# Weight sets prepared ahead of and behind the attention loop, and a split second product, in a kernel of attention, a dense layer and a mixture of experts

## The chip, the cores and the metric

The kernel runs on one core of a Trainium2 chip. The metric is the device time of one launch, in microseconds. The median before the change is 1552.59 us over three runs (1546.21 to 1553.19). The core's engines are TensorE (PE, with its weight loads as PEld), VectorE (DVE), ScalarE (ACT), GpSimd (POOL) and SyncE (SP, which here only issues DMAs).

## The reference

Three computations follow one another, all in float32: linear attention with a feature map (8 batches, 8 heads, 576 positions, 64 wide), a dense layer whose first part is a product of two projections, and a mixture of 8 experts of which each token takes one.

```python
def phi(x):
    proj = np.einsum('bhsd,df->bhsf', x, w_phi)
    proj = proj - np.max(np.abs(proj), axis=-1, keepdims=True)
    return np.concatenate([np.exp(proj), np.exp(-proj)], axis=-1)
q_p, k_p = phi(q), phi(k)
kv = np.einsum('bhsf,bhsd->bhfd', k_p, v)
num = np.einsum('bhsf,bhfd->bhsd', q_p, kv)
den = np.einsum('bhsf,bhf->bhs', q_p, np.sum(k_p, axis=2))[..., None] + 1e-06
x = num / den                                   # 4608 tokens x 512
x = ((x @ w1) * (x @ w2)) @ w3 @ w_out          # 512 -> 1024 -> 1024 -> 512
logits = x @ w_gate                             # 8 experts
expert_idx, gate_w = argmax(logits), the softmax at it
out[mask] = gate_w * (np.maximum(x[mask] @ e_w1[e], 0) @ e_w2[e])   # for each expert e
```

## The kernel before

Every product of float32 is made of three matmuls (`split3`, L186): both factors are split into a high part, rounded by ACT, and a low part, the difference, by POOL or DVE; high x high, high x low and low x high are added in PSUM.

**Stage 1.** The opening multiplies w3 by w_out, eight products (`w34_product`, j = 0 to 7; the last inside the first pair), so that the dense layer needs only one more product. Then 32 pairs of heads run, as batch b = 0 to 7 and c = 0 to 3: the first batch and the last are written out, the others are a loop (`pairs`, L445). In a pair POOL splits keys and queries (`split_kq`, L195; `q_low`, L475), PE makes the features, ACT the exponentials and the copies of the transposed queries (`qexp`, L709, with the copy in L718), DVE the maxima.

Beside the pairs runs a second job: the weights of the dense layer are prepared for a product with seven block products instead of eight (Strassen's, in Winograd's form). A *set* (the changed code says *unit*) holds, for 128 + 128 columns of w1 and w2, seven pieces: four as loaded (A11, A12, A22 and one more) and combinations of them, each with high and low part, 1.8 MB. One set is made per batch: SP loads the raw pieces, DVE makes four sums (`weight_sum`, L828), ACT seven high parts (`weights_high`, L727), POOL seven low parts (`weights_low`, L614), and SP stores the set in DRAM. The first of them is made in the opening. In the last batch, SP loads the first four sets into their slots (`load_slot`, L238), and before them the x of block 0 with its reciprocals (`load_x0`, 12 DMAs), from which POOL and ACT make the seven pieces of x.

**Stage 2, the blocks.** Nine blocks of 512 tokens, i = 0 to 8, of which 1 to 7 are a loop (`turns`). A block has eight columns j, one set each. The sets share five slots: SLOT_OF = (1, 0, 2, 4, 1, 3, 2, 4), and sets 1 and 5 stay (RESIDENT); the six others are loaded again in every block, as soon as the set ahead of them in the slot has been used (`slot_after`, L235). In a column PE makes the block products P1, P5, P4 of the column before, P6, P2, P3 and P7, six matmuls of 256 columns each. ACT copies out P1 and P5 (L310, L312) and U2 = P1 + P4 + P6 (L318); DVE makes the sums c11 (L326), c12 (L334) and c22 (L337) and multiplies the two halves (`product_t1`, L1698; `product_t2`, L1706). P5 of the next column waits for c12, P4 for c22, P2 for c11. The result of a column, 128 x 512, is split again (`high` by ACT, L1504; `low` by DVE, L1692) and goes, two columns later (LAG = 2), into the *second product* x2 (12 matmuls of 512 columns: four quarters of 128 tokens by three).

While block i runs, DVE computes the router's logits of block i - 1, 32 reductions (L1723), as many per column as LOGITS_AT says, then its choices (column 5), gates (column 6), places and slots (at the block's end). ACT evicts x2 in the first column of the next block (L1510), once the buffer of four row quarters is free (`x2_free`, given by SP when the stores have landed, `rows_landed`, L1225). SP, in order in a block: the next x, two reciprocal rows, set 4, two more reciprocal rows, sets 2 to 3 and so on:

```python
slot_after(i, 6, 2)
slot_after(i, 7, 3)
...
if has_before(i):
    store_block(i - 1)        # rows of block i - 1; waits for its gates
if more:
    slot_after(i, 2, 6)
if has_before(i):
    rows_landed(i - 1)
if more:
    slot_after(i, 3, 7)
```

POOL prepares the next block's x (multiplications L1344, combinations L348 to L362, low parts L373) and scatters the ids of the tokens sorted by expert (`scatter_ids`, L1353).

**Behind the blocks** the logits of block 8 come from PE (`router`), the first three tiles of expert 0 are gathered ahead (`first_gather`, L1367, tiles of 128 tokens; 0 to 2 by the ids that POOL reads back, L1430), a table of ids is made, and a loop over tiles runs the experts to the end.

## Time and profile before

| what | value |
|---|---|
| median of three runs | 1552.59 us (1546.21 to 1553.19) |
| the profiled execution | 1543.83 us, span 1542.1 us |
| PE busy | 1474.8 us (96%) |
| DVE, ACT, POOL busy | 1121.0, 775.6, 695.5 us |
| mean granted clock of TensorE | 0.987 |
| HBM traffic | 228.0 MB read, 67.6 written |

The span is the time from the first instruction to the last in one profiled execution. Busy shares over the whole span hide the stages, so the rows further down are taken by stage: attention up to about 444 us, block 0 from there to 516, blocks 1 to 7 to 979, the last block and the start of the experts to 1084. An arrow `<-` in brackets names what ended an engine's wait.

### The profile page before, as it was taken

The page shows a single profiled execution, that of the slowest core. Times are in us where ns is not written, and L with a number is a line of the kernel's source. Part 1 is how long each engine was busy: PE and PEld are TensorE (multiplying, and loading weights), DVE is VectorE, ACT ScalarE, POOL GpSimd, SP SyncE. Part 2 cuts the span into 40 slices and gives each one's busy share as a digit, 9 for nine tenths or more (in the row PEclk, how much of TensorE's full clock was granted, in tenths as well). Part 3 has the DMA queues.
Part 4 walks back from the last instruction along what each step waited for, and adds up shares of the span by engine and source line. Part 5 has one row for each costly group of instructions (what it writes and reads, how often), then busy time and mean ns, then how long its engine had stood idle before and what let it go on. Part 6 is the DMA issues. An engine that isn't in the chain of part 4 may idle for free.

```text
span 1542.1 us, 35175 instructions
## 1 busy us (share of the span) xinstructions
PE 1474.8 (96%) x9346; PEld 1329.2 (86%) x9347; DVE 1121.0 (73%) x2279; ACT 775.6 (50%) x1838; POOL 695.5 (45%) x808
## 2 busy tenths in 40 slices
PE   9999999999799999999999999996999999999998
PEld 8999999999798989888889988995888877888887
DVE  5688888888653687796877879684777777777553
ACT  4678778777651332323222232333556665766451
POOL 2587777877752524333444333404233333333322
PEclk9999999999999999999999999997999999999999
DMA  6375455455948659788697976754567767775442
GB/s 225 115 161 157 149 169 165 108 152 154 297 150 305 224 179 257 187 230 183 214 212 224 234 184 217 188 189 132 165 206 233 238 201 231 225 243 189 141 141 70
DMA packets 136531, 294.73 MB, mean 191 GB/s; under 512 B 54832, under 2 KB 85296, under 8 KB 132258
## 3 DMA queue, kind: packets, MB, share of 16 engines
q1 hardware_dynamic: 128578, 273.42, 60.4%
q0 software_dynamic: 7904, 20.69, 4.2%
q8 instruction: 26, 0.43, 0.1%
q14 instruction: 23, 0.19, 0.0%
HBM read 227.99 MB, written 67.64 MB: 192 GB/s over the span
## 4 chain that ended last, share of the span: by engine, by line
PE 59%; DMA 11%; issue 10%; DVE 10%; ACT 4%; SPq 3%; POOL 2%; DVEq 0%; ACTq 0%; POOLq 0%
PE bank L186 52%; PE bank L951 5%; DMA h_scratch<-xsf 4%; DMA kqraw<-kq 3%; DMA big<-w_scratch 2%; DVE wphisf L1723 2%; PE bank L963 2%; DVE absmax L864 1%; DVE arena L1723 1%; ACT big L1504 1%; DMA xsf<-rows_scratch,ids 1%; SPq L1316 1%; POOL big L479 1%; DMA arena<-we 1%; ACT big L716 1%
## 5 line engine op out<-in xcount | busy, mean ns | idle before, releaser
L186 PE MATMUL bank<-big,xs 128*128 (+1 forms) x2196 | 504.6, 391 | 2.9 <-issue 1.8
L186 PEld LDWEIGHTS bank<-big,xs 128*128 128x128 f32 x2196 | 412.9, 189 | 90.4 <-issue 5.1
L186 PEld LDWEIGHTS bank<-xs,big 128*128 128x128 f32 x3024 | 373.4, 193 | 34.0 <-DVE evict L334 12.1
L186 PE MATMUL bank<-xs,big 128*128 128x256 f32 x3024 | 382.4, 286 | 19.6 <-DVE evict L334 9.6
L186 PE MATMUL bank<-big 128*128 128x512 f32 (+1 forms) x1632 | 335.8, 349 | 15.5 <-POOL big L479 14.3
L186 PEld LDWEIGHTS bank<-big 128*128 128x128 f32 (+1 forms) x1632 | 251.9, 165 | 48.3 <-POOL big L479 16.1
L951 PE MATMUL bank<-bigf 128*128 128x66 f32 (+1 forms) x1152 | 149.4, 271 | 0.0
L373 POOL TENSOR_TENSOR xs<-arena,xs 128x512 fp32r<-128x512 f32 x56 | 79.1, 1451 | 149.9 <-ACT xs L367 149.9
L951 PEld LDWEIGHTS bank<-bigf 128*128 128x128 f32 x1152 | 144.1, 193 | 0.3
L200 POOL TENSOR_TENSOR kqs<-kqraw,kqs 128x256 fp32r<-128x256 f32 (+1 forms) x160 | 137.8, 861 | 12.8
L699 ACT ACTIVATE bigf<-arena 128x256 f32<-128x256 f32 (+1 forms) x320 | 110.3, 398 | 61.7 <-DVE arena L876 55.5
L186 PE MATMUL bank<-wphis,kqs 128*128 128x256 f32 x864 | 131.6, 291 | 0.2
L310 ACT COPY evict<-bank 128x256 f32<-128x256 f32 x72 | 27.1, 376 | 207.5 <-PE bank L186 207.5
L864 DVE TENSOR_REDUCE absmax<-bank 128x4 f32<-128x512 f32 (+1 forms) x160 | 100.6, 629 | 32.8 <-PE bank L186 32.2
L1344 POOL TENSOR_TENSOR arena<-arena,rin 128x512 f32<-128x512 f32 x32 | 50.0, 1580 | 160.0 <-DMA rin<-rec_scratch 127.6
L876 DVE TENSOR_TENSOR arena<-bank,absmax 128x512 f32<-128x512 f32 (+1 forms) x160 | 102.2, 639 | 18.0
L186 PEld LDWEIGHTS bank<-wphis,kqs 128*128 128x128 f32 x864 | 111.9, 190 | 1.5 <-DVE arena L876 1.1
L1723 DVE CUSTOM_DVE_ANT_0 wphisf<-arena 128x512 f32<-128x512 f32 x128 | 108.5, 848 | 0.1
L1723 DVE CUSTOM_DVE_ANT_0 arena<-arena 128x512 f32<-128x512 f32 x128 | 104.1, 813 | 0.0
L1426 POOL DMA_INDIRECT out<-xsf,ids x40 | 70.7, 1768 | 70.2 <-DVE xsf L1856 60.6
L1887 DVE TENSOR_TENSOR big<-arena,big (+1 forms) x28 | 64.0, 2290 | 44.1 <-ACT big L1057 44.1
L479 POOL TENSOR_TENSOR big<-qeraw,big 128x768 fp32r<-128x768 f32 x32 | 59.5, 1858 | 78.7 <-DMA kqraw<-kq 78.7
(227 smaller groups left out, 1876.4 us busy)
## 6 DMA issues: line engine op xcount, KB each, us to landing
big<-w_scratch SPq DMA_DIRECT2D x56, 1792.0 KB, 9.5
arena<-we SPq DMA_DIRECT2D x32, 1024.0 KB, 6.0
arena<-h_scratch SPq DMA_DIRECT2D x156, 128.0 KB
h_scratch<-xsf SPq DMA_DIRECT2D x38, 512.0 KB
kqraw<-kq SPq DMA_DIRECT2D x32, 576.0 KB, 4.0
w_scratch<-big SPq DMA_DIRECT2D x8, 1792.0 KB, 7.2
rows_scratch<-arena SPq DMA_DIRECT2D x36, 256.5 KB, 6.4
xT_scratch<-arena SPq DMA_DIRECT2D x32, 288.0 KB
```

Of the source, the lines that this page charges most:

```text
L186: ins = nc.tensor.matmul(out, left[a], right[b], start=first and n == 0, stop=last and n == 2, **more)
L200: pool.tensor_tensor(m["kqs"][:, 1, u, cols], m["kqraw"][:, u, cols], m["kqs"][:, 0, u, cols].bitcast(F32), ALU.subtract).then_inc(m["kq_l ...
L373: pool.tensor_tensor(x_views(m["xs"][:, 1])[1][n], x[n], x_views(m["xs"][:, 0])[1][n].bitcast(F32), ALU.subtract).then_inc(m["x_lo"], 1)
L479: eng.tensor_tensor(qes[:, 1, :, cols], qeraw[:, :, cols], qes[:, 0, :, cols].bitcast(F32), ALU.subtract).then_inc(qlo_done[n], 1)
L699: last = act.activation(ke[:, s, rows[0]:rows[-1] + 1], pm[:, rows[0]:rows[-1] + 1, 0], ACT.Exp, scale=1.0 - 2.0 * s)
L864: dve.tensor_reduce(absmax[:, bank, 0:n], proj_ps[bank][:, 0:2 * n * P].rearrange("p (t a f) -> p t a f", t=n, a=2), AX.X, ALU.max, apply_ ...
L876: dve.tensor_tensor(pm[:, rows[0]:rows[-1] + 1], proj_ps[bank][:, 0:2 * n * P].rearrange("p (t a f) -> p t a f", t=n, a=2), absmax[:, bank ...
L951: last = pe.matmul(kv_ps[:, s, cols[0]:cols[1]], ke[:, s, r], v[:, u, slots[0]:slots[1]].rearrange("p t d -> p (t d)"), start=r == 0 and s ...
L1344: pool.tensor_tensor(raw[c], raw[c], rin[:, c % 2].rearrange("p (t n) -> p t n", t=2), ALU.mult).then_inc(x_norm, 1)
L1426: pool.indirect_dma_start(t["out"], bass.IndirectOffsetOnAxis(m["ids"][:, 0:1], 0), ysb, None, bounds_check=N - 1, oob_is_err=False).then_ ...
L1723: dve.tensor_tensor_reduce(products[e % 2], x2[:, q, 0:DM], m["wgrows"][:, e * DM:(e + 1) * DM], 1.0, 0.0, ALU.mult, ALU.add, lg[:, n:n + ...
L1887: dve.tensor_tensor(ring[:, 1, ds(at, CW)], ahead[:, ds(slot, CW)], ring[:, 0, ds(at, CW)].bitcast(F32), ALU.subtract).then_inc(w_lo, 1)
```

## The change

- **Weight sets.** The loop over pairs no longer prepares any. The opening makes sets 0 to 3 (AHEAD = 4), staged in slots 3, 4, 3, 4 and stored in DRAM, the last of them staying where it is; block 0 makes sets 4 to 7 in its columns 1 to 5, both sums and low parts on DVE, and SP loads and stores around them (`first_turn`). Slots 0 to 2 are loaded in the last batch, one per pair.
- **x of block 0** is loaded two batches earlier (LATE = 5), its work on POOL and ACT is spread over eleven pairs, and three batches instead of one are written out behind the loop.
- **A column on DVE**: c12 and c22 come ahead of the low part; t2, then the logits, (2, 2, 6, 6, 6, 5, 5, 0) per column, choices in column 6 and gates in column 7, behind t2.
- **SP's order in a block**: set 6 goes ahead of the row stores, and `rows_landed` behind set 7's load.
- **The last block** has shares of its own (4, 4, 8, 8, 8), choices in column 4, gates, places and slots in column 5. The padding of the first expert's slots is fixed in two steps, for its first tile and for the three; ids and gathers follow one by one.
- **The second product** of two columns back is split: quarters 0 and 1 between P6 and P2, quarters 2 and 3 behind P7, in columns 2 to 6.

The diff, cut to its core:

```diff
-LOGITS_AT = (2, 2, 7, 7, 7, 7, 0, 0)
+LOGITS_AT = (2, 2, 6, 6, 6, 5, 5, 0)
+LAST_LOGITS_AT = (4, 4, 8, 8, 8, 0, 0, 0)
+AHEAD = 4
+STAGED = (3, 4, 3, 4)
+STORED = (0, 1, 2, 3, 4, 6, 7)
+XQ = FC + BQ - 1
...
+def store_unit(sp, m, j):
+
+    sp.wait_ge(m["wc_lo"], NP * j + NP)
+    slot = STAGED[j] if j < AHEAD else SLOT_OF[j]
+    sp.dma_start(m["wsets"][j].rearrange("p (s n) -> p s n", s=2), m["slots_f"][slot]
+                 ).then_inc(m["wc_out"][STORED.index(j) % 2], 16)
+
...
+def unit_sums(dve, m, j):
+
+    _, plain = unit_slot(m, j)
+    raw = [plain[:, k] for k in range(NP)]
+    dve.wait_ge(m["wc_in"][j % 2], 16 * (j // 2) + 16)
+    dve.tensor_tensor(raw[S1], raw[S3], raw[A22], ALU.add).then_inc(m["wc_sum"], 1)
+    dve.tensor_tensor(raw[S3], raw[A11], raw[S3], ALU.subtract).then_inc(m["wc_sum"], 1)
...
+def unit_high(act, m, j):
+
+    split, plain = unit_slot(m, j)
+    act.wait_ge(m["wc_in"][j % 2], 16 * (j // 2) + 16)
+    for k in range(NP):
+        if k >= S3:
+            act.wait_ge(m["wc_sum"], 4 * j + {S3: 2, S1: 2, S2: 3, S4: 4}[k])
+        act.copy(split[:, 0, k], plain[:, k]).then_inc(m["wc_hi"], 1)
+
+def unit_low(eng, m, j):
+
+    split, plain = unit_slot(m, j)
+    eng.wait_ge(m["wc_sum"], 4 * j + 4)
+    for k in range(NP):
+        eng.wait_ge(m["wc_hi"], NP * j + k + 1)
+        eng.tensor_tensor(split[:, 1, k], plain[:, k], split[:, 0, k].bitcast(F32), ALU.subtract).then_inc(m["wc_lo"], 1)
...
+        LATE = LAST - 2
...
-                if c == 1:
-                    sp.wait_ge(wc_lo, NP * b + NP)
-                    sp.dma_start(m["wsets"][ds(b, 1)].rearrange("a p (s n) -> p (a s) n", s=2), m["slots_f"][SLOT_OF[3]]
-                                 ).then_inc(wc_out, 16)
-                    if not at_end(b):
-                        load_wraw(b + 1)
-                if at_end(b):
-                    if c == 0:
-                        sp.wait_ge(rec_out, 32)
-                        sp.wait_ge(lists, 32 + 32 * BQ)
-                        for k in range(DC):
-                            load_x0(k)
-                    if c == 1:
-                        sp.wait_ge(wc_out, 16 * (FC - 1))
-                        load_slot(sp, m, 0)
-                        load_slot(sp, m, 1)
-                    if c == 2:
-                        load_slot(sp, m, 2)
-                    if c == 3:
-                        sp.wait_ge(wc_out, 16 * FC)
-                        load_slot(sp, m, 3)
+                if late_step(b, c) == 0:
+                    sp.wait_ge(rec_out, 32)
+                    sp.wait_ge(lists, 32 + 32 * BQ)
+                    for k in range(DC):
+                        load_x0(k)
+                if at_end(b) and c < AHEAD - 1:
+                    stored(sp, m, c)
+                    load_slot(sp, m, c)
...
             load_kq(0)
+            load_unit(sp, m, t, 0)
             load_w3(3)
+            load_unit(sp, m, t, 1)
             sp.wait_ge(masks_set, 2)
             load_v(0, 0)
-            load_wraw(0)
+            load_w3(4)
             sp.dma_start(m["wgate"][:], t["w_gate"]).then_inc(small, 16)
-            for j in range(4, FC):
-                load_w3(j)
+            load_w3(5)
+            store_unit(sp, m, 0)
+            load_w3(6)
+            stored(sp, m, 0)
+            load_unit(sp, m, t, 2)
+            store_unit(sp, m, 1)
+            load_w3(7)
             load_v(0, 1)
             load_kq(1)
+            stored(sp, m, 1)
+            load_unit(sp, m, t, 3)
+            store_unit(sp, m, 2)
+            store_unit(sp, m, 3)
...
+            for j in range(AHEAD):
+                unit_low(pool, m, j)
...
-                if j >= OPEN - 2:
-                    for k in ((0, 1, 2, 3), (4, 5, 6))[j - OPEN + 2]:
-                        weights_high(0, k)
+                if j in (0, 1, 3, 5):
+                    unit_high(act, m, (0, 1, 3, 5).index(j))
...
+            unit_sums(dve, m, 0)
             for j in range(OPEN):
                 if j + 2 < FC:
                     w3_low(j + 2)
                 w34_low(j)
-                if j == OPEN - 3:
-                    for k in range(4):
-                        weight_sum(0, k)
+                if j in (1, 3, 5):
+                    unit_sums(dve, m, (0, 1, 3, 5).index(j))
...
+            def first_turn():
+                load_unit(sp, m, t, 5)
+                sp.wait_ge(x_lo, NP)
+                load_x(sp, m, 1)
+                sp.wait_ge(p_mm[3], 1)
+                load_unit(sp, m, t, 4)
...
+                sp.wait_ge(m["rec_done"], B)
+                store_rec(sp, m, B - 1)
+                sp.wait_ge(p_mm[3], 3)
+                load_unit(sp, m, t, 6)
+                sp.dma_start(m["wgrows"], t["w_gateT"].to_broadcast([P, E * DM])).then_inc(wg_in, 16)
+                store_unit(sp, m, 4)
+                sp.wait_ge(p_mm[3], 4)
+                stored(sp, m, 3)
+                load_unit(sp, m, t, 7)
...
+                slot_after(0, 0, 4)
+                store_unit(sp, m, 6)
+                store_unit(sp, m, 7)
+                stored(sp, m, 6)
+                slot_after(0, 2, 6)
+                stored(sp, m, 7)
+                slot_after(0, 3, 7)
...
-                if has_before(i):
-                    store_block(i - 1)
                 if more:
                     slot_after(i, 2, 6)
-                if has_before(i):
-                    rows_landed(i - 1)
+                store_block(i - 1)
                 if more:
                     slot_after(i, 3, 7)
-                else:
+                rows_landed(i - 1)
+                if not more:
...
+            first_ids(0, 1)
             pool.wait_ge(ids0_set, 1)
             pool.wait_ge(rows_out, 16 * BQ * (NB - 2))
             pool.wait_ge(x_lo, NP * NB)
             first_gather(0)
             scatter_ids(NB - 2)
+            first_ids(1, FIRST)
+            pool.wait_ge(ids0_set, 2)
+            pool.wait_ge(rows_out, 16 * BQ * (NB - 1))
+            pool.wait_ge(gate_set, 1)
+            pool.wait_ge(xtr_mm, 1)
+            first_gather(1)
...
             pool.dma_start(idrows, m["idtab"][0:3 * P * P, :].rearrange("(r p n) o -> p r (n o)", r=3, p=P)
                            ).then_inc(idr_in, 16)
-            for g in range(1, FIRST):
-                pool.wait_ge(gate_set if g == 1 else gate_saved, g)
-                pool.wait_ge(xtr_mm, g)
-                first_gather(g)
-                if g == 1:
-                    first_weights_low(2)
...
+            pool.wait_ge(gate_saved, 2)
+            pool.wait_ge(xtr_mm, 2)
+            first_gather(2)
...
-                    if j == 6 and has_before(i):
+                    if j == (5 if not more else 7) and has_before(i):
                         exponents(i - 1)
                     if j >= 1:
                         high(i, j - 1)
+                    if not has_before(i) and 2 <= j < 6:
+                        if j == 3:
+                            act.wait_ge(m["num_done"], 4 * PAIRS)
+                        act.wait_ge(p_mm[3], (1, 1, 3, 4)[j - 2])
+                        if j == 5:
+                            stored(act, m, 3)
+                        unit_high(act, m, j + 2)
...
+                        sums_c12_c22(dve, m, i, j)
                     if j >= 1:
                         low(i, j - 1)
-                    if j == 6 and has_before(i):
+                    product_t2(i, j)
+                    if not has_before(i):
+                        if 2 <= j < 6:
+                            unit_low(dve, m, j + 2)
+                        if 1 <= j < 5:
+                            unit_sums(dve, m, j + 3)
+                        continue
+                    if j == 0 and not more:
+                        pad_to(1, 0)
+                    if j == 0:
+                        dve.wait_ge(wg_in, 16)
+                    share = LOGITS_AT if more else LAST_LOGITS_AT
+                    logits(i - 1, sum(share[:j]), share[j])
+                    if j == (6 if more else 4):
+                        dve.wait_ge(lg_done, BQ * E * i + 2)
+                        choices(i - 1)
+                    if j == (7 if more else 5):
                         gates(i - 1)
-                    if has_before(i) or j > 0:
-                        sums_c12_c22(dve, m, i, j)
-                    product_t2(i, j)
-                    if j == 0 and not more:
-                        pad_first()
+                    if j == 5 and not more:
+                        places(i - 1)
+                        slots(i - 1)
                     if j == 6 and not more:
                         first_weights(0)
-                    if has_before(i):
-                        if j == 0:
-                            dve.wait_ge(wg_in, 16)
-                        logits(i - 1, sum(LOGITS_AT[:j]), LOGITS_AT[j])
-                    if j == 5 and has_before(i):
-                        dve.wait_ge(lg_done, BQ * E * i + 2)
-                        choices(i - 1)
...
+                    pad_to(FIRST, 1)
                     first_weights(1)
                     rows_low(0)
-
-            def pad_first():
-
-                pad = m["pad"][:]
-                dve.wait_ge(cnt8_mm, 1)
-                dve.tensor_scalar(pad[:, 0:1], cnt8_ps[:, 0:1], -1.0, float(FIRST * P), ALU.mult, ALU.add
+                    first_weights(2)
...
+                    if j == FC - 1 or q == BQ - 1:
+                        last.then_inc(x2_mm, 1)
...
+                        if LAG <= j < FC - 1:
+                            x2_product(i, j - LAG, range(2))
                         if j == 1 and not more:
                             pe.wait_ge(cnt8_sb, 1)
+                        if j == 6 and not more:
+                            pe.wait_ge(slots_done, i)
...
+                    if j == 5 and not more:
+                        places(i - 1)
                     if LAG <= j < FC - 1:
-                        x2_product(i, j - LAG, range(BQ))
+                        x2_product(i, j - LAG, range(2, BQ))
```

The next rows show how the order of PE's matmuls changes at the end of block 0 (columns 5 to 7). `bank<-xs,big` with 256 columns are block products, `bank<-big` with 512 columns the second product. Before:

```order
L186 MATMUL bank<-xs,big 128x256 x42
L186 MATMUL bank<-big 128x512 x12
L186 MATMUL bank<-xs,big 128x256 x42
L186 MATMUL bank<-big 128x512 x6
L186 MATMUL bank<-xs,big 128x256 x6
L186 MATMUL bank<-big 128x512 x30
L1184 UNCONDITIONAL_BRANCH
```

And now, in the changed kernel (`split3` is at L196 there):

```order
L196 MATMUL bank<-xs,big 128x256 x24
L196 MATMUL bank<-big 128x512 x6
L196 MATMUL bank<-xs,big 128x256 x18
L196 MATMUL bank<-big 128x512 x6
L196 MATMUL bank<-xs,big 128x256 x42
L196 MATMUL bank<-big 128x512 x6
L196 MATMUL bank<-xs,big 128x256 x6
L196 MATMUL bank<-big 128x512 x30
L1215 UNCONDITIONAL_BRANCH
```

Twelve matmuls of the second product in one piece behind P7 have become six ahead of P2 and six behind P7; column 7 is as it was.

SP's queue at the end of a block of the loop: `rows_scratch<-arena` is a store of 128 token rows, `big<-w_scratch` the load of a set, an ISA row a wait on a semaphore or its increment. Before, the last of four stores and then sets 6 and 7:

```order
L1233 DMA rows_scratch<-arena 128x513
L1237 REGISTER_ALU
L240 DMA big<-w_scratch 128x2x1792
L1226 ISA
L1237 REGISTER_ALU
L240 DMA big<-w_scratch 128x2x1792
```

And now:

```order
L1264 DMA rows_scratch<-arena 128x513
L1268 REGISTER_ALU
L257 DMA big<-w_scratch 128x2x1792
L1257 ISA
L1215 REGISTER_ALU
L1215 COMPARE_AND_BRANCH
```

The load of set 6 has moved from behind the stores to ahead of them, and the wait for the stores (ISA at L1226, now L1257) from between the two loads to behind set 7.

POOL behind the last block: `id_scratch` holds the ids by place, `ids0` those of the first three tiles, `rows_scratch,ids` is a gather. Before:

```order
L1430 DMA ids0f<-id_scratch 128x1 x3
L1432 CAST ids<-ids0f 128x3
L1368 DMA arena<-rows_scratch,ids 128x513
L1357 DMA id_scratch<-rq,slot 49152x1 x4
L1438 DMA wphisf<-id_scratch 128x3x128
L1368 DMA xsf<-rows_scratch,ids 128x513
L1062 TENSOR_TENSOR big<-arena,big 128x2048 x2
L1448 IOTA arena 128x288
L1450 IOTA arena 128x128
L1368 DMA xsf<-rows_scratch,ids 128x513
```

And now:

```order
L1485 DMA ids0f<-id_scratch 128x1
L1487 CAST ids<-ids0f 128x1
L1422 DMA arena<-rows_scratch,ids 128x513
L1411 DMA id_scratch<-rq,slot 49152x1 x4
L1485 DMA ids0f<-id_scratch 128x1 x2
L1487 CAST ids<-ids0f 128x2
L1422 DMA xsf<-rows_scratch,ids 128x513
L1501 IOTA evict_56 128x288
L1503 IOTA evict_56 128x128
L1505 DMA wphisf<-id_scratch 128x3x128
L1422 DMA xsf<-rows_scratch,ids 128x513
L1093 TENSOR_TENSOR big<-arena,big 128x2048
```

The ids are read in two steps, the gathers stand ahead of the low parts of the experts' weights (128x2048), of which POOL now makes one instead of two.

## Rows read from the trace of the kernel before

**Rows 1.** Windows by stage: window us, PE, PEld, DVE, ACT, POOL busy, clock, DMA, GB/s.

```profile
54.00:390.00 336.00, 319.96 (x2687) 311.77 (x2685) 286.28 (x458) 265.04 (x746) 254.82 (x348) 1.00 0.54 155
390.00:444.00 54.00, 44.60 (x346) 43.90 (x346) 33.08 (x54) 35.39 (x96) 40.41 (x48) 0.91 0.73 240
444.00:516.00 72.00, 68.32 (x457) 62.55 (x456) 27.72 (x54) 19.81 (x47) 26.33 (x19) 0.98 0.73 263
516.00:979.00 463.00, 447.07 (x3051) 411.84 (x3050) 367.67 (x917) 135.25 (x308) 182.04 (x130) 1.00 0.80 210
1043.00:1084.00 41.00, 28.31 (x132) 24.07 (x130) 19.13 (x40) 14.36 (x23) 14.36 (x9) 0.75 0.44 129
```

**Rows 2.** Waits of PE in attention: waiting line <- releaser: us, times, longest.

```profile
PE bank L186 <- POOL big L479: 14.3, 9, 5.0
PE bank L963 <- ACT qeraw L718: 9.8, 14, 0.8
```

**Rows 3.** Instructions by line: operation, count | busy, mean ns | idle before, releasers.

```profile
L186 PE MATMUL bank<-xs,big 128*128 128x256 f32 x3024 | 382.4, 286 | 19.6 <-DVE evict L334 9.6 <-DMA big<-w_scratch 5.4 <-DVE abf L1698 2.9
L733 ACT CAST big<-arena 128x256 fp32r<-128x256 f32 x32 | 13.0, 416 | 0.0
L616 POOL TENSOR_TENSOR big<-arena,big 128x256 fp32r<-128x256 f32 x32 | 24.4, 782 | 21.0 <-ACT big L733 21.0
```

**Rows 4.** Timeline of PE, end of attention: start us, us, line [idle before <- releaser].

```profile
406.54 1.71 PE L186 MATMUL bank<-big 128*66 128x288 f32 x6 [5.05 <-POOL big L479]
424.10 1.00 PE L186 MATMUL bank<-big 128*66 128x288 f32 x6 [3.94 <-POOL big L479]
```

**Rows 5.** Timeline of PE behind the last block.

```profile
1046.16 3.60 PE L2041 MATMUL bank<-ident,arena 128*128 128x128 f32 x16 [2.06 <-ACT arena L1510]
1060.83 1.12 PE L2136 MATMUL bank<-ident,xsf 128*128 128x128 f32 x4 [6.22 <-DMA xsf<-rows_scratch,ids]
1078.40 1.12 PE L2136 MATMUL bank<-ident,xsf 128*128 128x128 f32 x4 [4.41 <-DMA xsf<-rows_scratch,ids]
```

**Rows 6.** Timeline of SP's DMA issues in the last batch.

```profile
398.42 0.58 SPq L508 DMA_DIRECT2D kqraw<-kq  x1
404.05 2.02 SPq L240 DMA_DIRECT2D big<-w_scratch  x2
409.55 0.35 SPq L508 DMA_DIRECT2D kqraw<-kq  x1
```

**Rows 7.** DMA issues: count, KB each, us from issue to landing.

```profile
w_scratch<-big SPq DMA_DIRECT2D x8, 1792.0 KB, 7.2
```

**Rows 8.** Timeline of POOL in the opening.

```profile
42.37 3.07 POOL L616 TENSOR_TENSOR big<-arena,big 128x256 fp32r<-128x256 f32 x4 [21.04 <-ACT big L733]
```

**Rows 9.** Timeline of DVE in block 2.

```profile
605.19 0.69 DVE L1723 CUSTOM_DVE_ANT_0 arena<-arena 128x512 f32<-128x512 f32 x1
609.96 1.77 DVE L1723 CUSTOM_DVE_ANT_0 arena<-arena 128x512 f32<-128x512 f32 x1
613.37 0.41 DVE L334 TENSOR_TENSOR evict<-evict,bank 128x256 f32<-128x256 f32 x1
```

**Rows 10.** Timeline of PE in block 2 and at its end.

```profile
603.51 2.91 PE L186 MATMUL bank<-big 128*128 128x512 f32 x12
633.16 4.57 PE L186 MATMUL bank<-xs,big 128*128 128x256 f32 x36 [1.26 <-DVE evict L334]
647.08 13.18 PE L186 MATMUL bank<-xs,big 128*128 128x256 f32 x108
```

**Rows 11.** Timeline of SP's DMA issues, end of block 2.

```profile
632.99 2.37 SPq L1233 DMA_DIRECT2D rows_scratch<-arena  x4
645.79 3.17 SPq L1051 DMA_DIRECT2D arena<-xT_scratch  x4
```

**Rows 12.** Waits of SP for the row stores, in the blocks.

```profile
SPq L1227 <- DMA rows_scratch<-arena: 63.6, 8, 8.7
```

**Rows 13.** Timeline of ACT, first column of block 3.

```profile
650.42 2.06 ACT L1510 COPY arena<-bank 128x512 f32<-128x512 f32 x4
```

240 lines of the change are left out of this document (120 added, 120 removed).

## The prediction

> **What bounds the kernel now.** I read the page first: TensorE is busy 96% of a span of 1542.1 us, so a gain can only come from its idle stretches and from stretches at a low clock. The table of windows by stage then shows where these lie [rows 1]: PE stands idle 16 us of 336 in seven steady batches of attention, 9 us of 54 in the last batch with a granted clock of 0.91, 4 of 72 in block 0, 16 of 463 in blocks 1 to 7, and 13 of 41 at the end of the blocks, with a clock of 0.75. No other engine is full in any of them. The waits of PE give each its cause: POOL's split of the queries, ACT's eviction of the transposed queries [rows 2], then in the blocks DVE's sums, the weight sets that land late, and DVE's product [rows 3]. The timelines of the ends of the stages show single waits: 5.05 and 3.94 us at the end of attention [rows 4], 2.06, 6.22 and 4.41 us behind the last block [rows 5].
>
> The sum is made against the profiled execution, 1543.83 us (the span and 1.7 us around it). The three timed runs are 1546.21, 1552.59 and 1553.19, so the profiled one lies 8.8 us under their median; the mean of all four is 1549, and I set the difference on that.
>
> **Attention, steady batches: -14.** The change takes out of a batch 7 casts on ACT of 0.416 us, 7 subtractions on POOL of 0.782 us [rows 3] and 4 sums on DVE, 1.8 MB stored and 0.5 loaded. PE waits there for just these engines: 14.3 us in nine waits on POOL, of which 5.05 + 3.94 belong to the end [rows 4], so 5.3; and 9.8 us in fourteen waits of at most 0.8 us on ACT [rows 2]. Together 15.1; 2.9 us of ACT and 5.5 of POOL per batch of 48.1 (336/7) cover waits of this size, so I take 14. Bounds: -15 (all) and -8 (half: a wait that weight work did not cause stays).
>
> **The load of block 0's x: 0.** SP issues its 12 DMAs ahead of a kq load that then goes out 11 us behind the one before it (409.55 against 398.42 [rows 6]), and PE waits 5.05 us for POOL, which splits that kq [rows 4]. The batch in which this is done moves from b = 7 to b = 5; the order on SP stays. The wait moves along. Bounds: -3 (spread x work) to +2.
>
> **Last batch: -3.4.** The slot loads stand two together between two kq loads in a batch that still digests the x load [rows 6], and PE waits 3.94 us [rows 4]. Now there is one slot load per pair, in a batch without the 12 DMAs. The 3.94 goes, with some 1.7 us of what the low clock costs (0.91 over these 54 us is about 44.6 x 0.09 = 4.0 us [rows 1]; the smaller part is put down to this wait, an estimate); I set against it three loads that each delay one kq by about the loop's ordinary POOL wait, 5.3/7 = 0.76. -3.94 - 1.7 + 2.28 = -3.4. Bounds -6 and 0.
>
> **Opening: +4.** Four weight sets instead of one: 3 x 7 casts on ACT (8.7 us at 0.416), 3 x 7 subtractions on POOL (16.4 us at 0.782 [rows 3]), 12 sums on DVE, and SP's stores of 1.8 and loads of 0.5 MB, each later load behind a store that takes 7.2 us to land [rows 7]. POOL has the room: it stood idle 21.04 us ahead of the one set's low parts [rows 8]; 28 low parts are 21.9 us, and the last set ends about when pair 1's kq is to be split, 1 to 2 us late (an estimate). ACT and DVE do their part between the products of w34, where a cast that waits for a load holds what is queued behind it, the next w3 parts, which PE needs: about 1 us each for unit 0 and for units 2 and 3. Bounds +1 (all hidden) and +8 (PE waits for one store).
>
> **Block 0: +3.** Units 4 to 7 come here: 28 subtractions and 16 sums on DVE. At 0.41 us, as the sums of the same 256 columns take [rows 9], that is 18 us. DVE had 27.7 busy of 72 [rows 1], so it fits, but at about 11 operations per column in columns 2 to 4, where the next columns' sums stand behind them. Bounds 0 and +9: POOL has about 8 operations on x in these columns, and the trace shows what a meeting costs: a logit operation of DVE takes 0.69 us, and 1.77 where POOL is at work [rows 9], so 8 x 1.1 = 9. Nearest is the free side: PE idled 3.7 us in 72. The Trainium skill, "SBUF — State Buffer", section "Who interferes with whom", says that a DVE instruction which reads two SBUF operands and a GpSimd instruction exclude each other for a whole instruction; the trace agrees with 1.77 against 0.69. All 44 added operations are of that kind, so by the rule this term is +8.8 in place of +3, and the forecast 6 us later.
>
> **Columns of blocks 1 to 7: -6.** PE waits 9.6 us for DVE's c12 (L334), its second block product in the next column, and 2.9 for t1 [rows 3]. The longest shown is 1.26 us, ahead of P5 of column 7 in block 2 [rows 10]: c12 stood behind the low part and the gates. The sums now go ahead of both, 0.7 us at least, and logits are spread 6, 6, 6, 5, 5 instead of 7 four times. Against it stands the split: the second product behind P7 shrinks from 12 matmuls (2.9 us [rows 10]) to 6, so P5 of the next column comes 1.4 us sooner and DVE must have c12 by then; P2 comes 1.4 later, where nothing waits. In columns 2 to 6 these nearly cancel. No matmul is added. Of 12.5 I take half. Bounds -11 and 0.
>
> **Row stores and set 3 and 6: +6.** Gates move from column 6, ahead of c12, to the end of column 7, so the stores that SP issued at 632.99 [rows 11] go out some 7.5 us later (about a column: seven block products at 4.57/6 = 0.76, and 2.9 for the second product [rows 10]). The four issues take 2.37 us, and SP waits for their landing up to 8.7 more [rows 11, 12]; with the later start the last lands at about 652: 5 us behind the block's end (647.08 [rows 10]) instead of 3 ahead of it. ACT's four evictions of x2 want that buffer at 650.42 [rows 13]; they begin 1.5 us late, and the evictions of P1, P5 and U2 of column 1 are queued behind them. PE's P6 there, due about 653.9 (the block's end and nine products), waits for that of P1: 652 + 2.06 + 0.4 = 654.5, and 1 to 2 us more where the stores land later. SP's x load (645.79), the recip loads and set 4 follow some 5 us later; set 4 is awaited already, 5.4 us in seven blocks [rows 3]. On the credit side, set 6 now leaves ahead of the stores. I take 0.85 in each of seven blocks, +6. Bounds 0 (ACT catches up) and +14 (2 us per block).
>
> **Behind the last block: -12.** 12.7 us of idle in 41, and 28.3 busy at a clock of 0.75 [rows 1], where at full clock it would be about 21. The logits of block 7 end earlier (24 of 32 in columns 2 to 4), gates at column 5, so stores, places and ids of block 7 come a column or two sooner, gather 1 waits no longer for the router, gather 2 no longer stands behind two low parts of weights. The waits of 2.06, 6.22 and 4.41 [rows 5] go, 12.7; some 4 us of half-clock work goes with them. A new one comes: the id table of the last block needs the count and one-hot tables of DVE, now with a further first_weights ahead of them, 4 to 5 us. -12.7 - 4 + 4.7 = -12. Bounds -16 and -6.
>
> **Sum.** -14 + 0 - 3.4 + 4 + 3 - 6 + 6 - 12 = -22.4. On the profile's own time that is 1521; on the mean of four, **1527**. The half-widths of the terms, taken as independent, add in squares to 13: 1514 to 1540 for this case alone.
>
> **Rivals.** *The row buffer decides (slower).* Stores that go out at the end of column 7 hold the x2 buffer, ACT's evictions and SP's queue with x, recips and set 4. Place: columns 0 to 4 of blocks 2 to 8. It decides once the stores land over about 10 us behind the block's end, when column 1's P6 waits for the whole rest: 5.5 us per block instead of 0.85, so 38.5 - 6 = +32 on the forecast, less 3 for the waits on set 4 that it covers: 1556. For it: SP waited 63.6 us in eight for these stores already [rows 12]. Against it: DMA engines are 80% busy, not full [rows 1]. Chance 0.11.
>
> *Block 0 and the opening are overloaded.* Units of work land on DVE in order, and PE waits for each: +9 in block 0 and +8 in the opening with +4 at its seam, less the 7 already counted: +14, so 1541. For it: 44 operations on DVE and 8 of POOL in five columns. Against: DVE at 38% there [rows 1]. Chance 0.17.
>
> *The loop's waits are not the weights'.* POOL's q split and ACT's copies then stay late because of kq loads and exponents; the term is -4 (waits on POOL that the casts and low parts did delay), not -14: 1537. For it: most single waits are under 0.8 us [rows 2], the size of an ordinary queue. Chance 0.14.
>
> **How the numbers follow.** The forecast's case has 0.58. About 0.5% of the median (7.8 us: under 1544.8 or over 1560.4) is what can be told from no change here. Faster: 0.57 of the first, 0.10 of the second rival, 0.10 of the third: 0.77. Slower: the upper part of the first rival and a joint failure, 0.10. The rest 0.13 is the same. The range 1503 to 1550 leaves out 0.03 below and some 0.12 above.
>
> **What would show it.** In attention, PE's waits on ACT's copy near zero and on POOL about 5. No wait of 3.94 in the last batch, one near 5 in b = 5. PE's idle time in block 0 under 8 us, and in the windows of blocks 1 to 7 below 16, with waits for c12 halved and waits on ACT's U2 at column 1 new. The end of the blocks with a clock over 0.9 and no wait over 5 us. Wrong: a span of blocks 1 to 7 over 470 us, or steady batches still at 48 us.

## The result

The changed kernel takes 1534.32 us in the median of four runs (1529.45 to 1535.25), the kernel before 1552.89: ratio 0.9884, interval 0.9849 to 0.9918. The forecast was 1527, its range 1503 to 1550. The sign and the size hold, the working does not: two large effects that it puts at about nothing, the split of the second product (a loss) and two tiles fewer in the loop of experts (a gain), nearly cancel.

The spans of the two profiled executions, 1542.1 and 1532.5 us, cut at the first matmul of each block (a block has 336 matmuls of 256 columns), show it. The last three rows are kernels of the experiments. All numbers are us.

| kernel | to the first matmul of block 0 | block 0 | blocks 1 to 7 | block 8 | the rest |
|---|---|---|---|---|---|
| before | 443.3 | 72.2 | 463.3 | 55.8 | 507.4 |
| changed | 425.7 | 78.5 | 497.4 | 58.4 | 472.5 |
| changed, old first padding | 425.7 | 78.5 | 497.1 | 59.0 | 492.0 |
| changed, no split | 428.2 | 78.5 | 471.4 | 58.6 | 468.2 |
| best | 424.0 | 71.5 | 459.9 | 57.5 | 470.5 |

Attention with the opening gives 17.6 us, the end 34.9; the seven blocks in the loop cost 34.1, block 0 6.3 and block 8 2.6. (The profiled execution of before is 9 us under its median, so the profiles differ by 9.6 and the medians by 18.6. In which stage these 9 us lie is not known; a loss that is read against that profile may be too large by as much.)

The windows by stage of the changed kernel, with the columns of [rows 1]: the batches up to b = 6, the last batch, block 0, blocks 1 to 7, the end of the blocks.

```profile
60.00:374.00 314.00, 306.83 (x2593) 303.04 (x2593) 259.18 (x414) 245.38 (x676) 217.37 (x307) 0.99 0.47 119
374.00:425.70 51.70, 49.88 (x426) 48.97 (x425) 43.87 (x71) 42.77 (x118) 39.66 (x46) 1.00 0.58 184
425.70:504.20 78.50, 68.17 (x459) 62.92 (x458) 48.23 (x98) 27.75 (x73) 22.22 (x16) 0.96 0.65 228
504.20:1001.60 497.40, 461.70 (x3054) 423.30 (x3053) 374.31 (x917) 135.98 (x308) 178.67 (x130) 0.97 0.70 196
1068.00:1109.00 41.00, 36.13 (x193) 30.35 (x194) 27.35 (x87) 18.58 (x30) 10.65 (x12) 0.96 0.53 161
```

Against [rows 1], attention has lost over half of its idle time and so has the end of the blocks, where the clock rose from 0.75 to 0.96. In blocks 1 to 7 PE idles 35.7 us, where before it was 15.9 (463.30 less 447.37, over the same seven blocks), and its busy time grew by 14.3 us at a clock of 0.97 instead of 1.00. The waits of PE in that window (us, times, longest):

```profile
PE bank L196 <- DVE evict L412: 12.6, 7, 1.8
PE bank L196 <- ACT evict L385: 8.6, 6, 2.5
PE bank L196 <- DVE abf L1764: 6.7, 5, 3.0
PE bank L196 <- DMA big<-w_scratch: 6.2, 4, 2.8
PE bank L196 <- DVE big L1758: 1.4, 2, 0.7
```

The waits for c12, the largest in [rows 3], are gone; in their place stand c22 (L412), once in each block, and ACT's eviction of P1 in column 1. The end of block 2 shows the first; PE's timeline from column 6 on, then DVE's:

```profile
624.70 1.55 PE L196 MATMUL bank<-big 128*128 128x512 f32 x6
626.09 5.20 PE L196 MATMUL bank<-xs,big 128*128 128x256 f32 x42
631.12 1.55 PE L196 MATMUL bank<-big 128*128 128x512 f32 x6
634.47 1.36 PE L196 MATMUL bank<-xs,big 128*128 128x256 f32 x6 [1.80 <-DVE evict L412]
...
707.67 0.98 PE L196 MATMUL bank<-xs,big 128*128 128x256 f32 x6 [1.80 <-DVE evict L412]
```

```profile
625.91 0.42 DVE L1772 TENSOR_TENSOR abf<-evict 128x256 f32<-128x256 f32 x1
626.25 0.68 DVE L1789 CUSTOM_DVE_ANT_0 arena<-arena 128x512 f32<-128x512 f32 x1
...
632.93 0.17 DVE L1816 TENSOR_TENSOR cum<-cum,rt 128x8 f32<-128x8 f32 x1
633.01 0.41 DVE L1764 TENSOR_TENSOR abf<-evict,bank 128x256 f32<-128x256 f32 x1
633.34 0.41 DVE L401 TENSOR_TENSOR evict<-evict,bank 128x256 f32<-128x256 f32 x1
633.67 0.41 DVE L409 TENSOR_TENSOR evict<-evict,bank 128x256 f32<-128x256 f32 x1
634.00 0.41 DVE L412 TENSOR_TENSOR evict<-evict,bank 128x256 f32<-128x256 f32 x1
```

P7 of column 6 ends at 624.7. P4 of column 7 is due after half a second product (1.4 us), column 7 (5.0) and another half (1.4): 7.8 us later. DVE needs 9.7 us from the same P7 to the end of c22 of column 7 (634.41): t2 (L1772), logits (L1789) and choices (to L1816), and only then t1 (L1764), c11 (L401), c12 (L409), c22 (L412). The difference is the wait of 1.80, within 0.1. Without the split the first half would be a whole second product, 2.8 us, and P4 due 9.2 us later. The last row shows what the clock adds: six matmuls behind the same wait take 1.36 us in block 2, and 0.98 in block 3.

### The profile page after: what moved, and what is told of

It is laid out like the page before. It is cut to its first block and busy times, and to the rows that moved or that the text cites. A ratio compares the mean times of both kernels' runs of the same rounds, so it can differ in the third digit from the quotient of the medians.

```text
span 1532.5 us, 34054 instructions
## 1 busy us (share of the span) xinstructions
PE 1457.5 (95%) x9252; PEld 1317.0 (86%) x9253; DVE 1125.4 (73%) x2287; ACT 769.0 (50%) x1812; POOL 652.5 (43%) x770
## 5 line engine op out<-in xcount | busy, mean ns | idle before, releaser
L196 PE MATMUL bank<-big,xs 128*128 (+1 forms) x2100 | 481.5, 390 | 10.9 <-DVE xs L1910 4.3
L196 PEld LDWEIGHTS bank<-big,xs 128*128 128x128 f32 x2100 | 393.0, 188 | 95.5 <-DVE xs L1910 5.2
L196 PEld LDWEIGHTS bank<-xs,big 128*128 128x128 f32 x3024 | 384.7, 195 | 63.0 <-DVE evict L412 15.6
L196 PE MATMUL bank<-xs,big 128*128 128x256 f32 x3024 | 393.5, 288 | 45.3 <-DVE abf L1764 15.6
L196 PE MATMUL bank<-big 128*128 128x512 f32 (+1 forms) x1632 | 351.9, 355 | 8.7 <-POOL big L560 7.3
L196 PEld LDWEIGHTS bank<-big 128*128 128x128 f32 (+1 forms) x1632 | 254.4, 169 | 39.3 <-POOL big L560 7.7
L766 ACT ACTIVATE bigf<-arena 128x256 f32<-128x256 f32 (+1 forms) x320 | 110.3, 398 | 51.4 <-DVE arena L910 45.2
L196 PE MATMUL bank<-wphis,kqs 128*128 128x256 f32 x864 | 131.5, 291 | 0.2
L210 POOL TENSOR_TENSOR kqs<-kqraw,kqs 128x256 fp32r<-128x256 f32 (+1 forms) x160 | 121.2, 758 | 12.8
L196 PEld LDWEIGHTS bank<-wphis,kqs 128*128 128x128 f32 x864 | 111.9, 190 | 1.0 <-DVE arena L910 0.9
L1563 ACT CAST big<-abf 128x512 fp32r<-128x512 f32 x72 | 44.7, 621 | 128.1 <-DVE abf L1764 128.1
L1789 DVE CUSTOM_DVE_ANT_0 wphisf<-arena 128x512 f32<-128x512 f32 x128 | 102.8, 803 | 5.4 <-ACT arena L1569 5.4
L1789 DVE CUSTOM_DVE_ANT_0 arena<-arena 128x512 f32<-128x512 f32 x128 | 102.8, 803 | 0.0
## 6 DMA issues: line engine op xcount, KB each, us to landing
rows_scratch<-arena SPq DMA_DIRECT2D x36, 256.5 KB, 6.2
```

The lines of the kernel that those rows point to most:

```text
L196: ins = nc.tensor.matmul(out, left[a], right[b], start=first and n == 0, stop=last and n == 2, **more)
L210: pool.tensor_tensor(m["kqs"][:, 1, u, cols], m["kqraw"][:, u, cols], m["kqs"][:, 0, u, cols].bitcast(F32), ALU.subtract).then_inc(m["kq_l ...
L766: last = act.activation(ke[:, s, rows[0]:rows[-1] + 1], pm[:, rows[0]:rows[-1] + 1, 0], ACT.Exp, scale=1.0 - 2.0 * s)
L1563: act.copy(ab[:, 0, j % 3], abf[:, j % 2]).then_inc(ab_hi, 1)
L1789: dve.tensor_tensor_reduce(products[e % 2], x2[:, q, 0:DM], m["wgrows"][:, e * DM:(e + 1) * DM], 1.0, 0.0, ALU.mult, ALU.add, lg[:, n:n + ...
```

## The experiments

Ratios are against the kernel before, on the same chip.

**The padding.** My theory at this point was that the end got shorter by two tiles, and that choices and gates, moved a column later, made the blocks longer; the rival for the blocks was the split.

```diff
                     if j == 0 and not more:
-                        pad_to(1, 0)
+                        pad_to(FIRST, 0)
```

> The changed kernel with one number put back: the first padding of expert 0 is again to three tiles instead of one. Theory: the count of tiles decides. In the changed kernel 38 scatters of the tile loop stand in the trace against 40 before, at 10.9 us each, so two tiles are 21.9 us; with the old padding expert 0 gets two empty tiles again, 40 scatters, about 1556 us, and nothing moves before the tiles. Rival: the shorter end comes from the new order of ids and gathers, and the padding is worth nothing: 38 scatters and 1534.

Measured: 1554.31 us, ratio 1.0023 (1.0003 to 1.0044). Nothing moves before the end, and the end grows from 472.5 to 492.0 us, 19.5 for two tiles. The DMA issues (count, KB) of the changed kernel, then of this one; each is the store of one tile in the loop over tiles:

```profile
h_scratch<-xsf SPq DMA_DIRECT2D x36, 512.0 KB
```

```profile
h_scratch<-xsf SPq DMA_DIRECT2D x38, 512.0 KB, 6.0
```

With the old padding the change as a whole gains nothing (0.2% slower). That padding fixed the places of expert 0 after seven blocks and filled them up to three tiles, 384; counted with the reference, expert 0 has 128 tokens by then and 576 one block later, so 256 empty places, two tiles, were appended for nothing. The gain depends on these data.

**Logits, choices and gates.** Two runs keep the split: gates and choices a column earlier, and only the logits taken out of column 6.

```diff
-LOGITS_AT = (2, 2, 6, 6, 6, 5, 5, 0)
+LOGITS_AT = (2, 3, 8, 8, 8, 3, 0, 0)
...
-                    if j == (6 if more else 4):
+                    if j == (5 if more else 4):
...
-                    if j == (7 if more else 5):
+                    if j == (6 if more else 5):
```

> The changed kernel with the logits of blocks 1 to 7 drawn forward, (2, 3, 8, 8, 8, 3), choices in column 5 and gates in column 6 (ACT's exponents too). Theory: the blocks lost 34 us because choices in column 6 hold c22 of column 7 (seven waits of 1.8) and gates in column 7 send the row stores so late that ACT's evictions hold column 1 (8.6 us), with the low clock behind these waits (14 us more busy time). Then blocks 1 to 7 take about 470 instead of 497 us: about 1508. Rival, the split of the second product did it: the waits move one column ahead and 497 stays, about 1534. With eight logits per column DVE may fall behind in columns 2 to 4: up to 5 us of that back.

```diff
-LOGITS_AT = (2, 2, 6, 6, 6, 5, 5, 0)
+LOGITS_AT = (2, 2, 7, 7, 7, 7, 0, 0)
```

> The changed kernel with the logits (2, 2, 7, 7, 7, 7), as before, and choices and gates where the change put them: column 6 then has choices alone. Theory: the seven waits of 1.8 for c22 in column 7 go, with the low clock behind them, and the late row stores stay: blocks 1 to 7 about 480 us, total about 1518. If the row stores alone make the loss, nothing moves: 1532. If the split does, 1534.

Measured: 1537.50 us (ratio 0.9917, 0.9886 to 0.9948) and 1537.97 (0.9913, 0.9881 to 0.9944). My theory of the blocks fell: they take 504.2 and 505.8 us. (In the first, ACT's exponents moved a column earlier too.) The waits of PE in the blocks of the first of them:

```profile
PE bank L196 <- DVE abf L1764: 32.8, 7, 5.2
PE bank L196 <- ACT evict L385: 9.4, 6, 2.5
PE bank L196 <- DMA big<-w_scratch: 1.4, 2, 1.1
```

The wait for c22 is gone, but it has only moved to where the logits now stand: to t1 (L1764), for which P1 of the column after next waits. In the second run it is the same: 23.8 us for t1, and 15.3 for ACT's evictions. With the split DVE has no slack to be shifted.

**No split.**

```diff
-                        if LAG <= j < FC - 1:
-                            x2_product(i, j - LAG, range(2))
...
-                        x2_product(i, j - LAG, range(2, BQ))
+                        x2_product(i, j - LAG, range(BQ))
```

> The changed kernel without the split: all four quarters of the second product stand behind P7 again. Theory: the split is worth little; c22 of column 7 and the evictions of column 1 stay late, since neither follows a split column closely: 1530 to 1538. Rival: the split makes the loss of the blocks, since the next column's P5 comes 1.4 us sooner: about 1505.

Measured: 1507.04 us, ratio 0.9723 (0.9693 to 0.9753). The rival was right: blocks 1 to 7 fall from 497.4 to 471.4 us. Their window without the split, and the waits from there to 1000 us (one of the seven on ACT, 0.8 us, falls in block 8):

```profile
506.70:978.10 471.40, 448.63 (x3053) 413.21 (x3052) 372.25 (x917) 134.59 (x308) 172.64 (x130) 0.99 0.73 207
```

```profile
PE bank L196 <- ACT evict L385: 9.3, 7, 1.9
PE bank L196 <- DMA big<-w_scratch: 4.9, 3, 2.3
PE bank L196 <- DVE big L1758: 4.8, 7, 0.7
PE bank L196 <- DVE evict L412: 4.0, 7, 0.6
PE bank L196 <- DVE abf L1764: 0.6, 1, 0.6
```

Each wait for c22 falls from 1.80 to 0.57 us, by about the 1.4 that the split had taken from DVE, t1's from 6.7 to 0.6 in all, and 13.1 of the 14.3 us of busy time at the lower clock come back.

**The split alone,** in the kernel before, with the same edit turned round:

```diff
+                        if LAG <= j < FC - 1:
+                            x2_product(i, j - LAG, range(2))
...
-                        x2_product(i, j - LAG, range(BQ))
+                        x2_product(i, j - LAG, range(2, BQ))
```

> The kernel before with the split of the second product alone. Theory now: the split is the loss. Between P7 of a column and the next column it leaves 1.4 us of other matmuls where there were 2.75, so all that DVE does behind P7 (sums, low part, t2, logits, then t1, for which P1 of the column after next waits) is due 1.4 us sooner; DVE runs at its limit where logits stand. Then the kernel before loses as well, with waits for c12 and t1 over 30 us instead of 12.5 and some low clock: 1565 to 1580. Rival: the split hurts only together with the new order on DVE: within 3 us of before.

Measured: 1567.87 us, ratio 1.0108 (1.0059 to 1.0158); blocks 1 to 7 take 485.1 us instead of 463.3. The waits there:

```profile
PE bank L186 <- DVE abf L1698: 22.2, 7, 3.9
PE bank L186 <- DVE evict L334: 2.9, 7, 0.7
PE bank L186 <- DMA big<-w_scratch: 0.5, 1, 0.5
```

The split costs 22 us by itself in the blocks of the two profiled executions (17 by the ratio) and 26 in the changed kernel (25 by the ratios): a loss with either order on DVE.

**Gates earlier, without the split.** The edits of the two runs above on the kernel without the split, with logits (2, 3, 8, 8, 8, 3) and (2, 2, 7, 7, 7, 7), both with choices in column 5 and gates in column 6.

> The changed kernel without the split, and with logits (2, 3, 8, 8, 8, 3), choices in column 5 and gates in column 6. Theory: with the 1.4 us back, DVE can carry eight logits in a column, and the rows are stored in time, so the waits on ACT's evictions in column 1 (9.3 us without the split) and for c22 (4.0) go: blocks 1 to 7 about 463 instead of 471 us, total about 1498. Rival: eight logits are too many also without the split: PE waits for t1 in column 4 or 5, and the total is 1507 or more.

> The changed kernel without the split, with the logits of before (2, 2, 7, 7, 7, 7), choices in column 5 and gates in column 6, behind t2; only the order of sums and low part is the change's. Theory: rows stored in time, no wait on ACT's evictions; choices behind seven logits make c12 of column 6 late by about 0.5 us as before: blocks 1 to 7 about 464, total about 1499. Rival: c12 and t1 wait as before (9.0 and 1.8 us): 1507.

Measured: 1521.60 us (ratio 0.9815, 0.9765 to 0.9865) and 1511.03 (0.9739, 0.9692 to 0.9786). The first is worse than 1507 and the second no better. The logits in the middle columns are too many again: PE waits 21.3 and 11.9 us for t1, where it was 0.6. And ACT's evictions still hold PE, 9.7 and 8.5 us, though the rows are ready a column sooner. In the second, SP's issues at the end of block 2, and ACT's timeline behind it:

```profile
621.29 2.34 SPq L1264 DMA_DIRECT2D rows_scratch<-arena  x4
625.44 0.52 SPq L257 DMA_DIRECT2D big<-w_scratch  x1
```

```profile
638.38 2.05 ACT L1569 COPY arena<-bank 128x512 f32<-128x512 f32 x4 [2.40 <-SPq L1258]
```

The stores went out at 621.3 and were over only at 638.3, 17 us later, where [rows 11, 12] have some 11: set 6, 1.8 MB, had been issued 0.8 us ahead of them and landed at 629.1, and set 7 came behind.

**SP's order,** on the second of these kernels:

```diff
+                store_block(i - 1)
                 if more:
                     slot_after(i, 2, 6)
-                store_block(i - 1)
+                rows_landed(i - 1)
                 if more:
                     slot_after(i, 3, 7)
-                rows_landed(i - 1)
```

> The kernel of the run with logits (2, 2, 7, 7, 7, 7) and gates in column 6, without the split, and with SP's order of before: row stores ahead of set 6, the wait for them between sets 6 and 7. In the former run the stores went out at 621.3 of a block that ended at 632.5, and yet landed at 638.3, with set 7's load, which was put behind them on the same queues. Theory: the place of the stores between two loads of 1.8 MB is what keeps the buffer, not the time of the gates; ahead of both they land within 11 us, PE's 8.5 us of waits on ACT's evictions in column 1 go: about 1500. Rival: the landing is set by the gates: 1509 with the same waits.

Measured: 1500.57 us, ratio 0.9719 (0.9672 to 0.9766; the kernel before was at 1544.82 beside it). The ratio alone does not tell it from the 0.9739 of the former run; the trace does. The waits on ACT's evictions are gone, and blocks 1 to 7 take 465.8 us instead of 475.7. What is late now are the sets:

```profile
PE bank L196 <- DMA big<-w_scratch: 14.7, 6, 4.8
PE bank L196 <- DVE abf L1764: 3.4, 3, 2.0
```

So with gates in column 6 it is the place of the stores in SP's queue, right behind the load of set 6, that keeps the buffer. In the changed kernel it is not. SP's issue at the end of block 2, and ACT's eviction behind it:

```profile
638.11 2.21 SPq L1264 DMA_DIRECT2D rows_scratch<-arena  x4
```

```profile
649.21 2.05 ACT L1569 COPY arena<-bank 128x512 f32<-128x512 f32 x4 [1.63 <-SPq L1258]
```

There set 6's load went out at 628.4 and landed at 636.5, before the gates were ready (637.8). The stores went out behind the gates and landed at 649.1, 11.0 us later and 5.0 us behind the block's end at 644.1, with set 7's load issued 0.1 us behind them. So either of two things makes the buffer late: gates in column 7, or a set's load just ahead of the stores. The order of before with the gates in column 7 was not run.

**Block 0.** PE lost 6.49 us in column 3 of block 0. PE's and DVE's timeline in the changed kernel:

```profile
453.79 4.67 PE L196 MATMUL bank<-xs,big 128*128 128x256 f32 x24 [6.49 <-DVE abf L1764]
```

```profile
448.58 0.42 DVE L292 TENSOR_TENSOR plain<-plain 128x256 f32<-128x256 f32 x1 [7.63 <-DMA plain<-w]
```

DVE stood in column 1 before the sums of set 4, whose load was late, and t1 was queued behind. The run, without the split:

```diff
+                sp.wait_ge(p_mm[3], 1)
+                load_unit(sp, m, t, 4)
                 sp.wait_ge(x_lo, NP)
                 load_x(sp, m, 1)
-                sp.wait_ge(p_mm[3], 1)
-                load_unit(sp, m, t, 4)
...
+                        if j == 2:
+                            unit_sums(dve, m, 4)
                         if 2 <= j < 6:
                             unit_low(dve, m, j + 2)
-                        if 1 <= j < 5:
+                        if 2 <= j < 5:
```

> The changed kernel without the split, and in block 0 set 4 is loaded ahead of the x of block 1, and its four sums stand in column 2 instead of column 1. In the trace of the changed kernel DVE waited 7.63 us for that load in column 1, with t1 queued behind it, and PE 6.49 us for t1. Theory: that wait goes, block 0 takes 72 instead of 78.5 us: about 1501. Rival: set 4's low parts, later now, hold PE as long in column 4, or POOL's contention makes them as late: 1507.

Measured: 1498.32 us, ratio 0.9656 (0.9610 to 0.9703). Block 0 takes 70.4 us instead of 78.5; one wait for t1 of 2.69 is left, in column 5. The changed kernel has its like, 2.50 in column 4. DVE's low parts ahead of that wait, and the next ones, show what it is:

```profile
457.13 6.81 DVE L316 TENSOR_TENSOR big<-plain,big 128x256 fp32r<-128x256 f32 x7
467.59 2.43 DVE L316 TENSOR_TENSOR big<-plain,big 128x256 fp32r<-128x256 f32 x7
```

The first seven ran while POOL combined the next block's x (457.0 to 462.7), the others when POOL was idle.

**Attention: casts and low parts put back,** one engine at a time, in the four batches of the loop. The calls stand where the work stood before; ACT's seven casts first, then POOL's seven subtractions.

```diff
+                    act.copy(m["spare"][:, at:at + 2 * P].bitcast(F32R), w34[:, 0, k, 0:2 * P].bitcast(F32))
```

> The changed kernel with seven casts of 128x256 put back on ACT in each of the four batches of the loop (b = 1 to 4), at the places where the kernel before had them; they read w34 and write a spare buffer that nobody uses. Theory: PE's waits of 0.75 us for ACT's copy of the transposed queries come from these casts, two per batch; a batch grows from 45.0 to 46.5 us, and the waits on POOL's split of the queries stay away. Rival one: the waits on ACT come from POOL or DVE being late upstream: a batch stays at 45.0. Rival two: ACT's casts also made the waits on POOL: 48.

```diff
+                        pool.tensor_tensor(m["spare"][:, at:at + 2 * P].bitcast(F32R),
+                                           w34[:, 0, k, 0:2 * P].bitcast(F32), w34[:, 1, k, 0:2 * P].bitcast(F32),
+                                           ALU.subtract)
```

> The changed kernel with seven subtractions of 128x256 put back on POOL in each batch of the loop (b = 1 to 4), three at c = 3 and four at c = 0, behind the split of the keys and queries as before; they read w34 and write a spare buffer. The seven casts of ACT alone left a batch at 45.0 us. Theory: POOL's subtractions delay the next pair's split and the low part of the transposed queries, and with these PE's products, so both kinds of waits, on POOL and on ACT's copy behind them, return: a batch of about 48. Rival: neither engine alone is enough (the casts set the time of the subtractions, or DVE's four sums and the loads and stores matter): a batch under 46.

One run each, 1525.35 and 1529.23 us. One batch, from one first transpose to that four pairs on: the kernel before, the changed one, with the casts, with the subtractions.

```profile
151.10:199.20 48.10, 45.86 (x387) 44.61 (x385) 41.30 (x67) 37.98 (x108) 37.20 (x52) 1.00 0.50 149
```

```profile
142.80:188.00 45.20, 45.07 (x386) 44.42 (x385) 38.16 (x63) 36.32 (x101) 30.61 (x44) 1.00 0.42 105
```

```profile
139.60:184.80 45.20, 45.06 (x386) 44.43 (x385) 38.18 (x63) 38.38 (x108) 30.43 (x44) 1.00 0.42 106
```

```profile
142.20:187.40 45.20, 45.06 (x386) 44.41 (x385) 39.19 (x63) 36.21 (x101) 36.29 (x51) 1.00 0.41 106
```

A batch stays at 45.2 us with the casts (ACT 38.4 busy) and with the subtractions (POOL 36.3). Neither alone made the waits; what is left of the weight work is DVE's four sums, the transfers, and the parts together. The trace of before points to the sums and the transfers. DVE's timeline, ACT's, PE's:

```profile
219.45 0.42 DVE L836 TENSOR_TENSOR wsum<-arena 128x256 f32<-128x256 f32 x1
219.90 1.95 DVE L836 TENSOR_TENSOR arena<-arena 128x256 f32<-128x256 f32 x1
```

```profile
223.36 0.72 ACT L699 ACTIVATE bigf<-arena 128x256 f32<-128x256 f32 x2 [2.40 <-DVE arena L876]
```

```profile
221.62 1.01 PE L186 MATMUL bank<-big 128*66 128x288 f32 x6 [0.67 <-POOL big L479]
225.94 0.55 PE L963 MATMUL bank<-ident,arena 128*128 128x128 f32 x3 [0.75 <-ACT qeraw L718]
```

One sum takes 0.42 us, the next 1.95 while POOL runs its L479 (219.76 to 221.57); ACT's next exponential then waits 2.40 us for DVE, and PE 0.75 for ACT at 225.94. This holds throughout: each of PE's twelve waits for this copy between 60 and 400 us comes 4.9 to 6.5 us behind a sum that was stretched to between 0.77 and 2.03 us, and the two pairs of sums that kept their 0.42 (at 124 and 364 us) have no such wait behind them. PE's waits for POOL follow a transfer: once in each of the batches b = 1 to 6 the load of the keys and queries goes out right behind the set's store and takes 8.2 to 8.8 us to land instead of 3.3 to 4.2. The one issued at 211.4 landed at 219.6, POOL's L479 began at 219.76, and PE waited for it (the row at 221.62). In the changed kernel, between 110 and 290 us, all these loads land within 4.1 us and PE never waits for POOL. Neither the sums nor the transfers were put back alone, so this is read from traces and not shown by a run.

**The best.** No split, the edit of block 0, SP's order of before, choices in column 5, gates in column 6, and:

```diff
-LOGITS_AT = (2, 2, 6, 6, 6, 5, 5, 0)
+LOGITS_AT = (3, 3, 6, 6, 7, 7, 0, 0)
```

> No split, block 0 with set 4 loaded ahead of x and its sums in column 2, SP's order of before, logits (3, 3, 6, 6, 7, 7), choices in column 5 and gates in column 6. Theory: waits on ACT's evictions (8.6) and on c22 and the low part (8.8) go from the run of 1498, and six logits in columns 2 and 3 keep t1 in time: blocks 1 to 7 about 460 instead of 471, total about 1488. Rival: choices behind seven logits in column 5 hold c12 and t1 for as much as is won: 1498.

Measured: 1482.57 us, ratio 0.9587 (0.9542 to 0.9632): 4.1% under the kernel before. Blocks 1 to 7 take 459.9 us, no more than before the change, and what PE waits for there is mostly sets (8.9 us in six waits).

## Why the prediction came out, point by point

That 1534 lies 7 us from the forecast is luck: the split (+26) was put at about nothing, the two tiles (-19.5) stand in no term, and the two nearly cancel. By the sign that the prediction itself named for being wrong, blocks 1 to 7 over 470 us, its working was wrong: they took 497.4. PE's idle time in block 0 was 10.3 us where the sign said under 8.

*Opening, +4.* Right: the same transposes of pair 0 come 5.0 us later (58.0 to 63.0).

*Steady batches and last batch, -17.4.* Right in sign, and 30% larger: -22.6 from there to block 0. Wrong in the engine: I priced ACT's casts and POOL's low parts because PE's waits name these engines [rows 2]. With either put back the waits do not return; the trace points to DVE's sums and to the kq load behind the set's store.

*The load of block 0's x, 0.* Right: no wait of this size in the last batch, one of 3.74 us at b = 5, where [rows 4] had 5.05.

*Block 0, +3.* It is 6.3. The larger loss, 6.49, was a wait at the head of DVE's queue, for a load, which no bound priced. The meeting of DVE and POOL is there too, as priced by its row: seven low parts stretched from 2.4 to 6.8 us, of which PE felt 2.5 to 2.7. With the load moved, all 44 operations stay in block 0 and it takes 70.4 us.

*Columns of blocks 1 to 7, -6.* This is the step that failed. "In columns 2 to 6 these nearly cancel" took c12 alone, which does move ahead of the low part. But everything that DVE does behind P7 is due 1.4 us sooner in each column, and the 1.4 us ahead of P2 help only P2, which never waited for its c11, since the rest of what waits for DVE (P5, P1, P4) stands ahead of P2. The split costs 26 us here, half of it work at the lower clock behind the waits (13.1), a term that the sum did not have.

*Row stores, +6.* Right in mechanism and nearly in size, 8.6 us: the stores go out behind the later gates and land 5.0 us behind the block's end, as forecast. What the working missed shows only where the gates come earlier: set 6's load, which it counts as a credit, then goes out just ahead of the stores and makes them as late (17 us to land).

*Behind the last block, -12.* The stretch up to the tiles did what was forecast: with the old padding the rest is 15.4 us shorter, block 8 3.2 longer, together -12.2. On top come the two tiles, -19.5. The padding stood in the diff; I read it as the order of gathers and did not ask how many times the loop of tiles then runs.

*Rivals.* The blocks lost 4.9 us each, nearly what the first rival priced (5.5), and at its place only a quarter of it; the rest was the split. The second rival has block 0's direction, and its cause for the smaller part. The third rival fell: the waits went with the weight work, though not with the part of it that was priced.

## What to carry to other kernels

Ask of a piece of matmul work that is moved: which engine worked under it, and whether that engine's results are due before or after the new place. An engine whose queue is full per period (here DVE, with logits, under the split) gained nothing from another order; time between its last input and its next deadline did help. And count what a change does to a data-dependent loop before pricing the order of its instructions.

## What was not expected of the hardware

The same wait of 1.80 us was followed by the lower clock in some blocks and not in others; the windows from that wait to the end of blocks 2 and 3 of the changed kernel, with the columns of [rows 1]:

```profile
634.40:644.10 9.70, 9.63 (x40) 8.26 (x41) 7.32 (x15) 2.98 (x6) 7.67 (x6) 0.82 0.68 161
707.60:716.80 9.20, 8.44 (x41) 6.85 (x42) 7.34 (x15) 2.97 (x6) 7.18 (x6) 1.00 0.65 159
```

The same work was 9.63 us busy at a clock of 0.82 and 8.44 at 1.00. And four stores of 256.5 KB each took 16.3 to 17.4 us to land where a load of 1.8 MB had been issued 0.8 us ahead of them (the two runs without the split and with earlier gates, blocks 1 to 7). They took 9.8 to 12.2 us where no such load was on its way, although another followed within 0.2 us (before, changed, no split, block 0 mended, best).
